# Moving small tiles in front of x, g and the weights in SBUF, and a semaphore signal ahead of the loads

## What was changed

The five small tiles and 96 bytes of filling are allocated in front of `x_hi`; with that no small tile lies between the early and the late slots. In the attention's set, tiles `counts`, `row_min` to `row_inv` move behind the large ones. SyncE signals `ops0` and `ops1` right after its first two loads.

```diff
--- before.py
+++ after.py
@@ -92,6 +92,15 @@
 
 
 
+        ca = sb(top, "ca", [P, 4], F32)
+        cb = sb(top, "cb", [P, 2], F32)
+        cb_abs = sb(top, "cb_abs", [P, 2], F32)
+        q_one = sb(top, "q_one", [P, 1], F32)
+        sum_eps = sb(top, "sum_eps", [P, 1], F32)
+        sb(top, "filling", [P, 24], F32)
+
+
+
         x_hi = sb(top, "x_hi", [P, KT, TOK], F32R)
         over = ExitStack()
         x2_raw = sb(over, "x2_raw", [P, KT, TOK], F32)
@@ -123,11 +132,6 @@
             w_in_slot[j] = weight_slot(top, f"win{j}")
         for j in range(EARLY_OUT):
             w_out_slot[j] = weight_slot(top, f"wout{j}")
-        ca = sb(top, "ca", [P, 4], F32)
-        cb = sb(top, "cb", [P, 2], F32)
-        cb_abs = sb(top, "cb_abs", [P, 2], F32)
-        q_one = sb(top, "q_one", [P, 1], F32)
-        sum_eps = sb(top, "sum_eps", [P, 1], F32)
 
 
         v_nat = sb(att, "v_nat", [P, 2, T * D], F32)
@@ -136,21 +140,21 @@
                for e in range(2)]
         opA, opB = [ops[e][0] for e in range(2)], [ops[e][1] for e in range(2)]
         pats = sb(att, "pats", [P, 4, P], BF16)
-        counts = sb(att, "counts", [P, 2], F32)
         proj_bd = sb(att, "proj_bd", [P, 2, KB], F32)
         ident = sb(att, "ident", [P, P], F32)
         E = sb(att, "E", [P, RING, S], F32)
         v_hl = [sb(att, f"v_hl{e}", [P, T, 2, D], F32R) for e in range(2)]
         pt_hi = sb(att, "pt_hi", [P, 2, T, HALF], F32R)
         pt_lo = sb(att, "pt_lo", [P, 2, T, HALF], F32R)
+        x_raw = [sb(att, f"x_raw{e}", [P, S], F32) for e in range(2)]
+        x_pair = sb(att, "x_pair", [P, S], F32)
+        x_norm = sb(att, "x_norm", [P, S], F32)
+        scale = sb(att, "scale", [P, S], F32)
         row_min = sb(att, "row_min", [P, RING], F32)
         row_sum = sb(att, "row_sum", [P, 2, T], F32)
         row_eps = sb(att, "row_eps", [P, 2, T], F32)
         row_inv = sb(att, "row_inv", [P, 2, T], F32)
-        x_raw = [sb(att, f"x_raw{e}", [P, S], F32) for e in range(2)]
-        x_pair = sb(att, "x_pair", [P, S], F32)
-        x_norm = sb(att, "x_norm", [P, S], F32)
-        scale = sb(att, "scale", [P, S], F32)
+        counts = sb(att, "counts", [P, 2], F32)
         slot = [ps(att, f"slot{i}", [P, 2, 512]) for i in range(2)]
         turn_ps = [ps(att, f"turn_ps{i}", [P, 512]) for i in range(2)]
         pv_ps = ps(att, "pv_ps", [P, 512])
@@ -1197,6 +1201,9 @@
 
                 for e in range(2):
                     eng.dma_start(nat[0][:, :, e, :], q_d[0, :, e]).then_inc(loads["q"], 16)
+
+                eng.sem_inc(loads["ops0"], 128)
+                eng.sem_inc(loads["ops1"], 128)
                 eng.wait_ge(loads["ready"], 1)
                 for x in range(2):
                     for e in range(2):
@@ -1213,9 +1220,6 @@
                     load_weight(0, "in", j)
                 for j in range(EARLY_OUT):
                     load_weight(0, "out", j)
-
-                eng.sem_inc(loads["ops0"], 128)
-                eng.sem_inc(loads["ops1"], 128)
                 sync_att(0)
                 with eng.Fori(1, PAIRS - 2) as p:
                     sync_att(p)
```

## The computation

```python
x = attention(q, k, v, proj)      # as (1536, 512)
h = x @ w_in                      # (1536, 2048)
g = P(h) / (Q(h) + 1e-06)         # cubic over quadratic in |h|
x = g @ w_out                     # (1536, 512)
h = x @ w_in2
g = h - np.tanh(h)
out = g @ w_out2
```

## The kernel as it stood

| what | value |
|---|---|
| median of 3 runs | 783.09 us (781.21 to 783.39) |
| profiled execution | 782.13 us, span 780.0 us |
| mean granted TensorE clock | 0.996 |
| PE busy | 766.5 us (98%) |
| PEld, DVE, ACT, POOL busy | 645.0, 537.1, 478.8, 155.7 us |
| chain that ended last | PE 97%, of which L818 34%, L789 34% |
| PE busy from 0 to 20 us | 9.79 us |

### Profiler output for the unedited kernel

The page is one execution under the profiler, slowest core; times in us unless marked ns, Lnnn a source line. Parts: engine busy times, 40 slices in busy tenths (PEclk is TensorE's granted clock), DMA queues, the critical chain, the costliest instruction groups (busy, mean ns, idle before and its releaser), DMA issues.

```text
span 780.0 us, 11965 instructions
## 1 busy us (share of the span) xinstructions
PE 766.5 (98%) x3840; PEld 645.0 (83%) x3840; DVE 537.1 (69%) x856; ACT 478.8 (61%) x940; POOL 155.7 (20%) x133
## 2 busy tenths in 40 slices
PE   4999999999999999999999999999999999999998
PEld 3899999999998877888888888888888888888886
DVE  3888988988997999999888888946442322232222
ACT  4888988988997878787666867755432222212221
POOL 5774575566566000000000000000000000000000
PEclk8999999999999999999999999999999999999999
DMA  7579778777744320000000232320000100001001
GB/s 192 122 171 208 171 174 190 184 177 175 170 116 122 119 82 1 1 0 1 1 0 15 56 106 84 106 67 1 1 0 1 55 0 1 1 14 41 0 1 55
DMA packets 65243, 58.11 MB, mean 75 GB/s; under 512 B 31792, under 2 KB 50480, under 8 KB 65200
## 3 DMA queue, kind: packets, MB, share of 16 engines
q1 hardware_dynamic: 63488, 57.09, 29.1%
q10 hardware_dynamic: 1712, 0.46, 0.3%
HBM read 29.57 MB, written 3.19 MB: 42 GB/s over the span
## 4 chain that ended last, share of the span: by engine, by line
PE 97%; DMA 1%; issue 1%; SPq 1%; ACT 0%; ACTq 0%; DVE 0%
PE acc L818 34%; PE h_ps L789 34%; PE slot L249 9%; PE turn_ps L375 8%; PE pv_ps L333 4%; PE pv_ps L335 4%; PE aux_ps L262 1%; PE aux_ps L271 1%; PE aux_ps L282 1%; DMA k_nat<-in_k 1%; SPq L1171 0%; PE turn_ps L292 0%; ACT E L455 0%; SPq L1091 0%; ACT kA L427 0%
## 5 line engine op out<-in xcount | busy, mean ns | idle before, releaser
L789 PE MATMUL h_ps<-x_hi,win_hi 128*128 128x512 f32 x384 | 152.1, 396 | 0.0
L789 PE MATMUL h_ps<-x_hi,win_lo 128*128 128x512 f32 x384 | 151.4, 394 | 0.0
L789 PE MATMUL h_ps<-x_lo,win_hi 128*128 128x512 f32 x384 | 150.9, 393 | 0.0
L839 ACT ACTIVATE g_hi<-pol 128x512 fp32r<-128x512 f32 x96 | 60.9, 634 | 128.2 <-PE acc L818 105.5
L1008 DVE TENSOR_TENSOR g_lo<-pol,g_hi 128x512 fp32r<-128x512 f32 x96 | 65.9, 686 | 102.1 <-ACT g_hi L839 101.9
L609 DVE TENSOR_TENSOR pt_lo<-turn_ps,pt_hi 128x384 fp32r<-128x384 f32 x192 | 97.9, 551 | 18.9 <-ACT pt_hi L516 17.2
L516 ACT ACTIVATE pt_hi<-turn_ps 128x384 fp32r<-128x384 f32 x192 | 84.2, 494 | 16.4 <-PE turn_ps L375 14.7
L567 DVE TENSOR_REDUCE row_min<-slot 128x1 f32<-128x768 f32 x96 | 90.5, 943 | 4.1 <-PE slot L249 4.1
L455 ACT ACTIVATE E<-slot,row_min 128x768 f32<-128x768 f32 x96 | 88.0, 917 | 5.4 <-DVE row_min L567 2.7
L789 PEld LDWEIGHTS h_ps<-x_hi,win_lo 128*128 128x128 f32 x384 | 72.1, 188 | 17.6
L789 PEld LDWEIGHTS h_ps<-x_lo,win_hi 128*128 128x128 f32 x384 | 72.1, 188 | 16.9
(11 more groups left out here) (119 smaller groups left out, 1379.6 us busy)
## 6 DMA issues: line engine op xcount, KB each, us to landing
win_raw<-in_moe_w_in SPq DMA_DIRECT2D x32, 256.0 KB, 3.1
wout_raw<-in_moe_w_out SPq DMA_DIRECT2D x32, 256.0 KB, 2.8
q_nat<-in_q SPq DMA_DIRECT2D x16, 192.0 KB, 3.5
v_nat<-in_v SPq DMA_DIRECT2D x8, 384.0 KB, 3.5
scale<-softmax_scale SPq DMA_DIRECT2D x16, 192.0 KB, 3.2
k_nat<-in_k SPq DMA_DIRECT2D x14, 192.0 KB, 3.6
qA<-q_hi SPq DMA_DIRECT2D x14, 192.0 KB, 2.6
qB<-q_hi SPq DMA_DIRECT2D x14, 192.0 KB, 3.0
```

The source lines that it names most:

```text
L789: mm = eng.matmul(h_ps[t % 4][:, :], w[:, ws], columns(x, kt, c), start=kt + n == 0, stop=kt == KT - 1 and n == 2)
L839: eng.activation(g_hi[:, t % TEMPS, :], pol[:, t % TEMPS, :], ACT.Copy).then_inc(mlp_sems["g_hi"], 1)
```

## Measured

Faster: a run takes 1.8% less time than it did.

The changed kernel took 767.79 us (median of 4 runs, 767.21 to 769.76) against 783.24 us: 15.5 us less, ratio 0.9817 with a 95% interval of 0.9803 to 0.9832. The prediction was 776 us with a range down to 771.5 us. The two profiled executions, 782.13 and 767.21 us, are 14.9 us apart; the second is the fastest of its four.

What follows compares the result with a forecast made beforehand. TensorE, 98% busy, was taken as the bound. Terms of 4.3 us (h matmuls), 2.5 (output matmuls) and 1.0 (start) summed to 7.8, taken as 7: likeliest 776 us, range 771.5 to 782.5.

Steps and rivals of the forecast that it cites:

- the cause named for the dense part: Weight slots at the same place within 2048 bytes as x and g give faster matmuls; 4.3 us for h, 2.5 for output.
- The target pace: Dense part: late slots reach early slots' pace, gaining 0.04 or 0.08 us per h step, 0.03 per output step.
- The first chunk: Dense part's first chunk: no term of its own, its steps counted like all others in the 4.3 and 2.5 us.
- The start: First scores, waiting 2.37 us until 14.52 us for SyncE's signal: first softmax step moves about 1.3 us, 1 us kept.
- The strongest rival: Dense part: absolute place decides, early slots lose 1.8 us, about 786 us; slower by over 0.3% got 0.06.
- The place within 2048 bytes: Dense part: speed depends on operands' relative place within 2048 bytes, which the change makes the same for all slots.

## Afterwards

### Why the prediction was wrong

The direction was right, and so was the cause named for the dense part: where the weights lie in SBUF against x and g. What failed is the size: 15.5 us came where about 7 were forecast. The pace that a good place would give was set too slow, and the gain at the start lacked TensorE's clock.

**The main cause.** In the dense part the weights and x or g now lie at a distance that is good for TensorE, and a 128x512 fp32r matmul takes 226.7 ns and not 233.3. With the placement changed alone (one filling of 96 bytes behind the small tiles, which puts the weight slots behind them, the late ones, 256 bytes and no longer 160 past x, g and the slots in front, the early ones) the kernel took 770.19 us against 782.70, so 12.5 us of the 15.5 come from it. The traces agree: from the first h matmul to the end it is 545.6 to 545.7 us in all four kernels with 160 bytes between, and 533.7 to 533.9 us in the five with 0 or 256 in which the splits are shared as before. The rest is the start: with the signal moved alone the kernel took 779.73 us against 783.06, 3.3 us.

**The target pace.** The prediction took the pace of the early slots, 2.73 and 2.77 us for twelve matmuls, as what every slot would reach, and so a gain of 0.03 to 0.08 us a group. This is the step that failed. All groups fell to 2.72 us, the early ones with them. Matmuls run alone showed that the early pace was not undisturbed: groups at equal places take 2.72 us by themselves, 2.77 us in turn with groups whose stationary operand is 160 bytes further, and 2.73 us in turn with groups whose moving operand is. That is what an early h group took in layer 0, beside late output weights that are stationary, and in layer 1, where they are moving. For the output matmuls the error was largest: 0.03 us a group was counted, 0.08 was measured (2.80 to 2.72). For the five chunks behind the first, the forecast comes to 3.8 us for the h matmuls and 2.1 for the output. The traces give 5.2 us for h (223.2 us before, 218.0 after, summed over its groups) and 11.8 - 5.2 = 6.6 us for the output matmuls and the end.

**The first chunk.** The sum counted all six chunks alike, about 0.9 us for the first. It gave 0.15 us: 84.06 us before and 83.91 after. Busy times of the kernel before, first chunk and the rest (TensorE, its weight loads, VectorE, ScalarE, GpSimd):

```profile
234.00:318.00 84.00, 84.00 (x377) 68.27 (x376) 79.58 (x124) 65.34 (x115) 11.78 (x13) 1.00 0.26 75
318.00:765.00 447.00, 447.00 (x1922) 360.63 (x1921) 256.30 (x391) 211.75 (x357) 0.00 (x0) 1.00 0.08 24
```

In the first chunk VectorE is busy 79.6 of 84 us, since it also splits the weights; in the rest 256 of 447. After the change TensorE gains 0.7 us in the chunk's first 49 us, then waits 0.8 us for VectorE's g_lo, and is from there on where it was before, with groups of 2.80 to 2.85 us from 284 to 309 us, a stretch in which VectorE never rests. When four more of VectorE's splits went to GpSimd the groups there fell to 2.72 us, but TensorE lost 3.2 us between 260 and 280 us to waits for VectorE and GpSimd, and the chunk took 85.96 us. So this error went the other way and hid part of the first one.

**The start.** The prediction counted 1 us for the first scores' earlier start, of 1.3 possible, and nothing for the clock. The start did move by 1.1 us, but the part before the dense layers gave 3.1 us in the profiled executions. The difference is TensorE's clock: before, behind an idle gap of 2.37 us, the granted clock was 0.50 from 16 to 20 us and 0.71 from 20 to 24, and the prediction read the wait but not this column. With the gap filled by 14 extra matmuls and the signal left late, so with no earlier start, the kernel was 1.9 us faster (780.79 against 782.70 us), which is the clock alone.

The Trainium skill's page "TensorE: Matmul & The Clock Gate", section "What's actually happening", says that the throttled clock is the default and activity releases it. The trace agrees in the kernel's first matmuls: three of 128x128 last 0.87 us at 5.42 us, as three of the same shape do at 20.36 us, where the granted clock is 0.50, and not 0.50 us as at 22.29 us:

```profile
5.42 0.87 PE L292 MATMUL aux_ps<-ident,q_nat 128*128 128x128 f32 x3 [5.42 <-DMA q_nat<-in_q]
...
20.36 0.85 PE L262 MATMUL aux_ps<-ident,q_nat 128*128 128x128 f32 x3
...
22.29 0.50 PE L262 MATMUL aux_ps<-ident,q_nat 128*128 128x128 f32 x3
```

But the gap alone does not decide. Before, the first score matmuls behind it still ran at full pace, and the clock fell at about 15.5 us, with TensorE at work for a microsecond. In the changed kernel the gap is 1.15 us and the profiled execution kept its clock; the same kernel without the filling, with the same gap, ran its first scores from 13.44 us on at half pace (granted clock 0.50 from 14 us) and reached the dense part at 232.4 us and not 231.2. And with the signal moved alone, two of six executions took 782.1 and 782.2 us and not 779.3 to 780.2, and the one of them that was profiled was at half pace before the gap. So the clock's part of the gain, about 2 us, comes in some executions and not in others, and the profile of the changed kernel, its fastest execution, was lucky in this.

**The strongest rival,** that the absolute place decides, was wrong. With 256 bytes in front of everything the kernel took 782.80 us, as before, and with all operands back at the early slots' old place, 128, 770.62 us.

**The place within 2048 bytes.** The prediction asked that the operands begin at the same place within 2048 bytes. That is enough but not needed: 256 bytes apart is as good. The filling of 96 bytes in the change bought nothing that these runs show either; without it, with all operands at 288, the kernel took 768.46 us, within the spread.

What stays open: why the distance costs at all, and why 272 bytes cost nothing while 16 and 224 did; why TensorE's clock falls in some executions and not in others of the same kernel; and whether VectorE's load in the first chunk can be taken off without making new waits.

### What to carry to other kernels

Where TensorE is the bound and its matmuls sit a few per cent above the best distance between starts, look at where the stationary and the moving operand lie against each other: five small tiles between two sets of weights cost 12.5 us here, and 96 bytes of filling gave them back. Other shapes were only tried in part: with 256 moving columns the same distance cost nothing or 3.3 ns, by the number of stationary ones. Measure a matmul's undisturbed pace with such matmuls alone before taking any group of the kernel as the target, since a slow neighbour slows a group at good places too. And read the granted clock, and the distance between starts, beside a wait at the start: a start 1.1 us earlier gave 3.1 us here where the clock stayed up, but it did not stay up in every execution.

### What the hardware showed that was not expected

- 128x512 fp32r matmuls, run alone: 226.7 to 227.7 ns with both operands at the same place or 256, 512, 1024 or 1536 bytes apart, and 226.9 at 272; 232 to 234 ns at most other distances down to 4 bytes, and 228.3 to 231.7 at 8, 192, 208 and 240. The excess of 6.4 ns at 160 bytes shrinks to 3.4 with 384 moving columns and to none with 256, but with 64 stationary and 256 moving columns it is 3.3.
- The disturbance reaches into the next group: 2.77 us for twelve matmuls in turn with disturbed ones whose stationary operand is shifted, 2.73 where it is the moving one, 2.72 by themselves.
- The granted-clock column can miss a low clock: in the profiled run with the signal moved alone it says 1.00 from 12 to 20 us, while pairs of score matmuls follow at 0.64 us and not 0.34. Nor does it show the half pace of the first matmuls, at 5.4 us, in any run of the kernel. The distance between starts is the better witness.
- Extra matmuls do not always hold the clock. In one execution eight of them took 2.3 us and not 1.3, TensorE being at half pace already, and put off the work behind them to 15.16 us.
